# Combine weights turned four tiles at once, multiplied in 32-row products in plain float32; nine weight pieces held early instead of seven

**Trace summary.** One profiled execution on the slowest core, in us unless ns is written; L12 is line 12 of the kernel. 1 busy time (PEld: TensorE's weight loads), 2 busy tenths in 40 slices (PEclk: granted clock), 3 DMA queues, 4 the chain that ended last, 5 costly groups with the idle time before them and its releaser, 6 DMA issues.

```text
span 527.4 us, 15890 instructions
## 1 busy us (share of the span) xinstructions
PE 509.8 (97%) x6610; PEld 387.0 (73%) x6610; DVE 445.0 (84%) x828; ACT 401.3 (76%) x778; POOL 0.2 (0%) x4
## 2 busy tenths in 40 slices
PE   8899999999999999999999999999999999999983
PEld 7667877877787778778777877787787777645543
DVE  5898999999999999999999999999999999642143
ACT  1878989888988898898889888988988898512032
POOL 0000000000000000000000000000000000000000
PEclk9999999999999999999999999999999999999996
DMA  8983275335122311312131322113122227999997
GB/s 346 416 334 119 64 262 180 121 105 181 43 93 70 103 43 62 101 57 87 62 103 43 88 74 78 68 62 102 58 87 61 83 81 289 412 408 409 408 410 298
DMA packets 23400, 85.31 MB, mean 162 GB/s; under 512 B 2593, under 2 KB 2721, under 8 KB 21409
## 3 DMA queue, kind: packets, MB, share of 16 engines
q1 hardware_dynamic: 23184, 84.09, 43.6%
q10 hardware_dynamic: 144, 0.20, 0.1%
HBM read 77.99 MB, written 6.29 MB: 160 GB/s over the span
## 4 chain that ended last, share of the span: by engine, by line
PE 89%; DMA 4%; ACT 2%; SPq 1%; DVE 1%; issue 1%; ACTq 0%
PE hb L409 18%; PE hb L411 17%; PE hb L410 17%; PE gb L339 9%; PE sl L456 4%; PE at L339 4%; PE mb L433 4%; PE at L386 3%; PE at L362 3%; DMA place<-w 2%; DMA g<-w_in 2%; PE at L599 1%; PE hb L599 1%; PE mb L441 1%; PE hb L345 1%; ACT w_hi L835 1%
## 5 line engine op out<-in xcount | busy, mean ns | idle before, releaser
L409 PE MATMUL hb<-w_hi,x_hi 128*128 128x512 f32 x384 | 162.6, 423 | 1.1 <-DVE x_lo L922 1.1
L411 PE MATMUL hb<-w_hi,x_lo 128*128 128x512 f32 x384 | 151.9, 396 | 0.0
L410 PE MATMUL hb<-w_lo,x_hi 128*128 128x512 f32 x384 | 151.3, 394 | 0.0
L716 ACT ACTIVATE hs<-hb 128x512 f32<-128x512 f32 x96 | 57.2, 596 | 48.0 <-PE hb L411 46.8
L411 PEld LDWEIGHTS hb<-w_hi,x_lo 128*128 128x128 f32 x384 | 72.2, 188 | 17.8
L409 PEld LDWEIGHTS hb<-w_hi,x_hi 128*128 128x128 f32 x384 | 72.2, 188 | 15.4 <-issue 1.4
L410 PEld LDWEIGHTS hb<-w_lo,x_hi 128*128 128x128 f32 x384 | 72.5, 189 | 11.9
L931 DVE SCALAR_TENSOR_TENSOR qq<-h,few,ab 128x512 f32<-128x512 f32 x96 | 71.9, 749 | 10.6 <-ACT h L718 10.4
L936 DVE SCALAR_TENSOR_TENSOR tt<-tt,cst,hs 128x512 f32<-128x512 f32 x96 | 72.2, 752 | 3.4
L723 ACT ACTIVATE qq<-qq,few 128x512 f32<-128x512 f32 x96 | 70.2, 732 | 5.8 <-DVE qq L931 4.4
L946 DVE SCALAR_TENSOR_TENSOR g<-tt,cst,qq 128x512 f32<-128x512 f32 x96 | 71.5, 747 | 2.3 <-ACT qq L727 0.2
(11 more groups left out here) (154 smaller groups left out, 548.1 us busy)
## 6 DMA issues: line engine op xcount, KB each, us to landing
place<-w SPq DMA_DIRECT2D x60, 512.0 KB, 10.3
v_in<-v_windows SPq DMA_DIRECT2D x24, 520.0 KB, 3.8
kw<-k_windows SPq DMA_DIRECT2D x24, 512.0 KB, 4.6
qT<-q_t SPq DMA_DIRECT2D x24, 256.0 KB, 2.7
wout<-w_out_t SPq DMA_DIRECT2D x4, 1024.0 KB, 14.7
wout<-w_out SPq DMA_DIRECT2D x4, 1024.0 KB, 6.7
g<-w_in SPq DMA_DIRECT2D x3, 1024.0 KB, 10.5
out_dram<-o_c SPq DMA_DIRECT2D x6, 512.0 KB, 4.9
```

Source lines behind the costliest of these rows:

```text
L409: mm(o, x_hi[:, p, xs], w_hi[:, f, kd, :], start=kd == 0, stop=False)
L410: mm(o, x_hi[:, p, xs], w_lo[:, f, kd, :], start=False, stop=False)
L411: i = mm(o, x_lo[:, p, xs], w_hi[:, f, kd, :], start=False, stop=kd == KD - 1)
```

**Old kernel.**

- time, median of 3: 527.86 us (527.72 to 528.7)
- time of the profiled execution: 529.32 us
- span of the profiled execution: 527.4 us
- TensorE busy (matmul): 509.8 us, 97%
- VectorE, ScalarE busy: 445.0 us (84%), 401.3 us (76%)
- DMA: 85.31 MB; HBM read 77.99 MB, written 6.29 MB
- expert weight loads: `place<-w` x60 of 512.0 KB
- ScalarE idle before the copy `hs<-hb` (96 times): 48.0 us, 46.8 of it for TensorE
- shares of the chain that ended last: PE 89%, DMA 4%, ACT 2%, the rest under 2% each

**Computes.**

```python
# 1: per head, 32 queries against 8 memory keys and a window of 56-key slots: softmax(q k^T / 8) v
# 2: rational activation
h = x @ w_in                                   # 3072x512 @ 512x2048
P = a[0] + a[1] * h + a[2] * h2 + a[3] * h3
Q = 1.0 + np.abs(b[0]) * np.abs(h) + np.abs(b[1]) * h2
g = P / (Q + 1e-06);  x = g @ w_out            # 2048x512
# 3: soft mixture
logits = x @ phi                               # 3072 x 32 slots
d = softmax(logits, over tokens);  slot_input = d.T @ x
slot_out[e] = maximum(slot_input[e] @ w1[e], 0) @ w2[e]    # w1 8x512x1024, w2 8x1024x512
c = softmax(logits, over slots);   out = c @ slot_out      # 3072x32 @ 32x512
```

**Modification.** The combine weights of four tiles of one parity (tiles 8a+m, +2, +4, +6) are put side by side as 128 columns and turned in one transpose, six in all in place of 48 products, with no high and low parts. The slot rows stand four times, once per 32 rows, in plain float32; a tile's product takes 32 rows of both. The order within a group of four pairs is: the first tile of each of the four pairs, then the second of each. Both halves of the columns now use five PSUM banks. The buffers `qq` and `pT` and one of two `ab` are gone (`q` is written over `h2`, `pT` over `sc`), and the region for early pieces grows from seven to nine; the places to be used again are 41 instead of 39.

```diff
-        pT = sb("pT", [P, HP * P])
-        ab = sb("ab", [P, 2, 512])
+        ab = sb("ab", [P, 512])
-        qq = sb("qq", [P, 2, 512])
-        early = sb("early", [P, 7168])
+        early = sb("early", [P, 9216])
+        pT = sc[:, :, :, :].rearrange("p a b c -> p (a b c)")
-        c_hl = gT[:, 4:16, :].rearrange("p a (t h s) -> p (a t) h s", h=2, s=NS)
+        c_all = gT[:, 4:10, :].rearrange("p a b -> p (a b)")
-        EARLY, ATT, WF, LATE, LEFT_G, TMP = 7, 3, 16, 2, 2, 5
+        EARLY, ATT, WF, LATE, LEFT_G, TMP = 9, 3, 16, 2, 2, 3
-        spots += [in_wout + QB * i for i in range(4)]
+        spots += [in_wout + QB * i for i in (0, 1, 2, 3, 6, 7)]
-                if n < 6:
+                if n < 7:
                     for i in range(2 * (n - 2), min(2 * n - 2, EARLY)):
                         load_quarter(i // 4, i % 4)
...
             def combine_turns():
-                pe.wait_ge(comb_step, 8)
-                for j in range(N // 4):
...
-                    for m in range(4):
-                        x = c_hl[:, 4 * j + m, :, :].rearrange("p a b -> p (a b)")
-                        for r in (slice(0, 2 * NS), slice(2 * NS, 4 * NS)):
-                            i = mm((gb, mb)[j % 2][r, m * P:m * P + P], x, ident[:, :], start=True, stop=True)
-                    i.then_inc(cT_psum, 1)
+                pe.wait_ge(comb_step, 7)
+                pe.wait_ge(hT_act, 1)
+                for m in range(4):
+                    i = transpose(gb[:, m * P:m * P + P], c_all[:, m * P:m * P + P])
+                i.then_inc(cT_psum, 1)
+                pe.wait_ge(hT_dve, 1)
+                for m in range(2):
+                    i = transpose(mb[:, m * P:m * P + P], c_all[:, (4 + m) * P:(5 + m) * P])
+                i.then_inc(cT_psum, 1)
...
             def combine(ch):
-                for j in range(PAIRS):
...
-                    for m in range(2):
-                        i = mm(o_bank[ch][j % len(o_bank[ch])][:, HC * m:HC * m + HC], cT4[:, 2 * j + m, :], s4[:, cs],
-                               start=True, stop=True)
-                    i.then_inc(o_psums, 1)
+                nb = len(o_bank)
+                for a in range(PAIRS // 4):
+                    for m in range(2):
+                        for r in range(4):
+                            j = 4 * a + r
...
+                            rows = slice(NS * r, NS * r + NS)
+                            i = mm(o_bank[j % nb][:, HC * m:HC * m + HC], cT[rows, 2 * a + m, :], s_rows[rows, cs],
+                                   start=True, stop=True)
+                            if m == 1:
+                                i.then_inc(o_psums, 1)
...
             def hidden_reads(b, t, f):
-                need(act, q_done, m - 1)
                 A(hs[:, e, :], hb[:, e, :], ACT.Copy).then_inc(h_copied, 1)
-                A(ab[:, e, :], hb[:, e, :], ACT.Abs, scale=bc[:, 0:1])
+                need(act, q_done, m)
+                A(ab[:, :], hb[:, e, :], ACT.Abs, scale=bc[:, 0:1])
+                need(act, g_done, m - 1)
                 A(h2[:, e, :], hb[:, e, :], ACT.Square).then_inc(h_read, 1)
...
                 act.wait_ge(rep_psum, ch + 1)
-                A(s4[0:64, cs], mb[0:64, cs], ACT.Copy).then_inc(s4_act, 1)
+                A(s_rows[:, cs], mb[:, cs], ACT.Copy).then_inc(s_kept, 1)
...
-                V.tensor_copy(s_hi[64:128, cs].bitcast(f32r), mb[64:128, cs]).then_inc(s4_dve, 1)
-                dve.wait_ge(s4_dve, 2 * ch + 1)
-                V.tensor_tensor(s4[64:128, cs], mb[64:128, cs], s_hi[64:128, cs], ALU.subtract).then_inc(s4_dve, 1)
```

More of the change, by code:

```diff
@@ L90, in build @@
         so = g[:, 1, 0:512]
-        s_hi = g[:, 1, 512:1024]
         sip = g[:, 1, 1024:1536]
@@ L125, in build @@
         o_place = [nc.alloc_sbuf_tensor_at("o_a", [P, 8, 2 * HC], f32, offset=in_wout),
-                   nc.alloc_sbuf_tensor_at("o_b", [P, 4, 2 * HC], f32, offset=in_tmp + 2 * QB),
+                   nc.alloc_sbuf_tensor_at("o_b", [P, 4, 2 * HC], f32, offset=in_tmp + QB),
                    nc.alloc_sbuf_tensor_at("o_c", [P, 12, 2 * HC], f32, offset=in_early)]
@@ L132, in o_out @@
             return o_place[0][:, j, :] if j < 8 else o_place[1][:, j - 8, :]
-        cT4 = nc.alloc_sbuf_tensor_at("cT4", [P, N, P], f32r, offset=in_wout + 16 * QUARTER)
-        s4 = nc.alloc_sbuf_tensor_at("s4", [P, DM], f32r, offset=in_wout + 16 * QUARTER + 4 * N * P)
+        cT = nc.alloc_sbuf_tensor_at("cT", [P, N // 4, P], f32, offset=in_wout + 4 * QB)
+        s_rows = nc.alloc_sbuf_tensor_at("s_rows", [P, DM], f32, offset=in_wout + 4 * QB + N * P)
+        assert N * P + 4 * DM <= 2 * QB
         hb = ps("hb", [P, 2, 512])
@@ L143, in build @@
         sl = ps("sl", [P, 512])
-        o_bank = [[at[:, 0, :], at[:, 1, :], gb[:, :]], [at[:, 2, :], sl[:, :], at[:, 0, :], at[:, 1, :], gb[:, :]]]
+        o_bank = [at[:, 0, :], at[:, 1, :], gb[:, :], at[:, 2, :], sl[:, :]]
         h_banks = [hb[:, 0:2, :], at[:, 0:2, :]]
@@ L220, in build @@
         rep_psum = sem("rep_psum")
-        s4_act = sem("s4_act")
-        s4_dve = sem("s4_dve")
+        s_kept = sem("s_kept")
         o_psums = sem("o_psums")
@@ L311, in _ @@
                     sp.wait_ge(g_done, N * FC)
-                elif i == RING - 4 or i == RING - 2:
-                    sp.wait_ge(si_psum, (i - RING + 4) // 2 + 1)
+                elif RING - 6 <= i < RING and (RING - i) % 2 == 0:
+                    sp.wait_ge(si_psum, (1, 2, 4)[(i - RING + 6) // 2])
                 elif i >= RING:
@@ L606, in expert_turns @@
                     if grp:
-                        pe.wait_ge((cT_act, cT_dve)[half], N // 8)
+                        pe.wait_ge((cT_act, cT_dve)[half], 1)
                     for j in range(4):
@@ L648, in combine @@
                 cs = slice(HC * ch, HC * ch + HC)
-                pe.wait_ge(s4_act, ch + 1)
-                pe.wait_ge(s4_dve, 2 * ch + 2)
+                pe.wait_ge(s_kept, ch + 1)
                 if ch == 0:
                     pe.wait_ge(hT_act, 2)
-                for j in range(PAIRS):
[L654 to L659, removed]
-                    for m in range(2):
-                        i = mm(o_bank[ch][j % len(o_bank[ch])][:, HC * m:HC * m + HC], cT4[:, 2 * j + m, :], s4[:, cs],
-                               start=True, stop=True)
-                    i.then_inc(o_psums, 1)
+                    pe.wait_ge(cT_act, 1)
+                    pe.wait_ge(cT_dve, 1)
+                nb = len(o_bank)
+                for a in range(PAIRS // 4):
+                    for m in range(2):
+                        for r in range(4):
+                            j = 4 * a + r
+                            q = PAIRS * ch + (j - nb if j >= nb else -1)
+                            if m == 0 and q >= 0:
+                                pe.wait_ge((o_dve, o_act)[q % 2], q // 2 + 1)
+                            if m == 0 and q >= 1:
+                                pe.wait_ge((o_act, o_dve)[q % 2], (q + 1) // 2)
+                            rows = slice(NS * r, NS * r + NS)
[3 more added lines that the diff above has]
+                                i.then_inc(o_psums, 1)
             for kd in range(KD):
@@ L700, in pT_copy @@
                 need(act, o_psum, n)
-                A(pT[:, :], at[:, 2, :], ACT.Copy).then_inc(pT_sb, 1)
+                A(pT, at[:, 2, :], ACT.Copy).then_inc(pT_sb, 1)
             def x_high(b, t):
@@ L722, in inverse @@
                 act.wait_ge(q_done, m + 1)
-                A(qq[:, e, :], qq[:, e, :], ACT.Ln, bias=cq[:, 0:1]).then_inc(ln_done, 1)
+                A(h2[:, e, :], h2[:, e, :], ACT.Ln, bias=cq[:, 0:1]).then_inc(ln_done, 1)
             def inverse2(m, e):
                 act.wait_ge(ln_done, m + 1)
-                A(qq[:, e, :], qq[:, e, :], ACT.Exp, scale=-1.0).then_inc(r_done, 1)
+                A(h2[:, e, :], h2[:, e, :], ACT.Exp, scale=-1.0).then_inc(r_done, 1)
             def gT_copy(b, t, f):
@@ L869, in _ @@
                 if grp:
-                    act.wait_ge(cT_psum, N // 4)
+                    act.wait_ge(cT_psum, 2)
                 A(hT[grp][:, 0:4, :].rearrange("p a b -> p (a b)"), gb[:, :], ACT.Copy).then_inc(hT_act, 1)
-                for j in range(0, N // 4, 2) if grp == 0 else ():
-                    act.wait_ge(cT_psum, j + 1)
+                if grp == 0:
+                    act.wait_ge(cT_psum, 1)
                     act.wait_ge(si_psum, FC)
-                    A(cT4[:, 4 * j:4 * j + 4, :].rearrange("p a b -> p (a b)"), gb[:, :], ACT.Copy).then_inc(cT_act, 1)
+                    A(cT[:, 0:4, :].rearrange("p a b -> p (a b)"), gb[:, :], ACT.Copy).then_inc(cT_act, 1)
             for ch in range(2):
@@ L882, in _ @@
                     act.wait_ge(o_psums, q + 1)
-                    A(o_out(ch, j), o_bank[ch][j % len(o_bank[ch])], ACT.Copy).then_inc(o_act, 1)
+                    A(o_out(ch, j), o_bank[j % len(o_bank)], ACT.Copy).then_inc(o_act, 1)
         @block.vector
```

(23 more changed lines are left out.)

**Forecast.** From about 442 us to the end the kernel was taken as bound by DMA, not TensorE. 527.86 - 2.56 (bytes) - 0.3 (earlier first store) = 525.0 us, range 524.0 to 526.6.

**After the run.** The kernel now needs 0.68% less time.

The changed kernel takes 524.71 us (median of 4, 524.49 to 524.81) against 527.93 us of the kernel before (527.72 to 528.7, 4 runs on the same chip): a ratio of 0.9932, 95% interval 0.9918 to 0.9946. Its profiled execution took 524.7 us with a span of 522.9 us. That of the kernel before took 529.32 us, 1.4 us above its own median, so the two spans (527.4 and 522.9 us) differ by more than the times do.

What follows compares the result with a forecast made beforehand.

Steps and rivals of the forecast that it cites:

- The bytes: After the loop: two more pieces held early take 2 x 524,288 bytes out of the full DMA stretch, saving 2.56 us.
- The turns: Combine weights on TensorE: 96 products, 6.4 us busy, shrink to six transposes; some 5 us less, counted as nothing.
- The slot rows: Behind the last weights: the low part goes, so the first store could be issued some 0.3 us before 516.0.
- The products: Combine products: if four row groups overlap, four pairs take 0.9 us against 1.7 us at the pace of before.
- The rival for slower: Combine: row groups do not overlap, half the columns takes 10.3 us instead of 5.2; about 531 us; chance of slower 0.09.
- The loop: Loop time stays: its new waits for `q` and `g` are fulfilled before ScalarE comes to them.

**Why the prediction was right, and where its reasons were wrong.**

The prediction was 525.0 us, within 524.0 to 526.6, and the kernel took 524.71 us, 0.9932 of the kernel before. The main cause of the gain is the two pieces of 512 KB that are held early, which need not be brought after the loop; but they pay only because the turns (the transposes of the combine weights on TensorE) became short as well. With nine pieces and the old combine the ratio was 0.9996, with the new combine and seven pieces 1.000, with nine pieces, the old products and only a third of the old turns 0.994. Neither part alone gains anything that can be told; together they gain 3.2 us. The prediction had the first part and its size, and put the second at nothing; that the change contained both is to that extent luck.

**The bytes: right, also in size.** The prediction took 1.05 MB at 410 GB/s, 2.56 us, off the time. The profiled executions bear this out. In windows of 2 us from 500 us on, let idle time be the missing part of the DMA share times the window, and the end of DMA the start of the last windows, which are not full, plus their shares times their lengths; a share above 1 counts as full:

| kernel | DMA ends | idle | difference |
|---|---|---|---|
| before (7 held) | 525.2 | 1.2 | 524.0 |
| seven held | 528.8 | 4.7 | 524.1 |
| seven held, idle products in TensorE's waits | 524.4 | 0.3 | 524.1 |
| after (9 held) | 521.5 | 0.2 | 521.3 |
| nine held, old combine | 524.5 | 3.1 | 521.4 |
| nine held, idle products ahead of the new turns | 526.5 | 4.6 | 521.9 |
| nine held, second half's products held back | 523.8 | 2.7 | 521.1 |
| nine held, short old turns | 521.4 | 0.5 | 520.9 |

The windows of the kernel before from which its line comes, and those of the kernel after:

```profile
512.00:514.00 2.00, 0.94 (x10) 0.30 (x2) 0.89 (x2) 0.38 (x1) 0.00 (x0) 1.00 0.98 410
514.00:516.00 2.00, 1.42 (x9) 1.45 (x10) 1.35 (x4) 0.60 (x1) 0.00 (x0) 0.81 0.85 360
516.00:518.00 2.00, 2.00 (x11) 2.00 (x10) 1.68 (x3) 1.37 (x3) 0.00 (x0) 0.50 0.78 301
518.00:520.00 2.00, 1.17 (x7) 0.96 (x6) 1.47 (x3) 1.55 (x3) 0.00 (x0) 0.84 0.81 315
...
524.00:526.00 2.00, 0.00 (x0) 0.00 (x0) 0.00 (x0) 0.00 (x0) 0.00 (x0) 0.50 0.56 223
```

```profile
510.00:512.00 2.00, 1.53 (x19) 1.16 (x18) 0.30 (x1) 0.60 (x2) 0.00 (x0) 1.00 0.98 406
512.00:514.00 2.00, 1.65 (x17) 1.06 (x16) 1.20 (x3) 1.03 (x3) 0.00 (x0) 1.00 0.94 391
...
520.00:522.00 2.00, 0.00 (x0) 0.00 (x0) 0.00 (x0) 0.00 (x0) 0.00 (x0) 0.50 0.74 301
```

The last column has two levels, 524.0 to 524.1 with seven pieces held and 520.9 to 521.9 with nine, so the second holds to about 1 us; between the kernel before and after they are 2.7 us apart. The rest of each kernel's end is time in which DMA had nothing to do.

**The turns: wrong.** The prediction said that the 5 us of TensorE which the short turns give back lead only to a longer wait for weights, "so I count nothing". With seven pieces they do: TensorE waited 4.0 us for weights, and the ratio was 1.000. With nine it is false: in the kernel after TensorE waits for weights 0.75 us before stage 13 of the 16 stages of the expert layers, and about 0.3 us at the last ones, where the kernel before waited 0.5 us. Putting 5.2 us of idle products in front of the new turns took the ratio from 0.9932 to 1.002, some 4.6 us. The kernel before had TensorE waiting for its last weights for only 0.5 us: a full DMA and a TensorE that is nearly as late. Taking 2.56 us off DMA alone makes TensorE the later one. With nine pieces and the old combine the second half's outputs came only 0.6 us sooner (first store at 515.43 us for 516.00), and DMA was dry for 3.1 us in all (0.03 of it busy from 514 to 516 us). The total came out near 525 us because the change shortened both; the sum did not know that it needed the turns. The profile before had the warning: from 500 to 511 us TensorE was busy 10.07 of 11 us.

**The slot rows: a term of 0.3 us that measured 0.06.** The prediction gave 0.3 us to the missing low part of the slot rows, by an earlier first store. From the last weights to the first store of the second half it took 4.82 us before (511.18 to 516.00) and 4.76 us after (507.69 to 512.45). The products did start sooner, 2.85 us behind the last weights instead of 3.40 (510.54 and 514.58), but the new order does the first tile of four pairs before the second of any, so that the first copy out starts 1.16 us behind the first product (511.70) instead of 0.51 us (515.09). What was won on the slot rows was mostly lost on the order. What makes up the rest of the 3.2 us beyond the 2.6 us of bytes is, as far as the profiles show it, some of the idle DMA of before (1.2 us, against 0.2 after); how much of it an ordinary execution had, and not just the profiled one, stays open.

**The products: overlap right, the comparison wrong.** The rival for slower was that products on four row groups do not overlap, at 531 us. They do: in the kernel after the instruction into bank `gb` comes every 0.21 us (511.06, 511.28, 511.49), with one for each of the four row groups in that time, though a single one lasts 0.37 us. Four pairs took 0.97 us (510.54 to 511.51), near the predicted 0.9. The Trainium skill ("TensorE: Matmul & The Clock Gate", "Measured speedup vs the span model") gives 3.07 times for four row tiles of 512 columns. Here the gain is larger, by an estimate from this case's rows: the idle products on all 128 rows, 128 columns each, came every 0.12 us (46 in 5.40 us), which makes 0.23 us for 256 columns, and four row groups did 256 columns each in 0.21 us, about four times.

But the 1.7 us that four pairs were said to need before came from a row that mixes the first half, at the full clock, with the second, mostly at half clock. At the full clock four old products started within 0.57 us (503.08 to 503.65), and eight new ones within 0.97 us, nearly the same pace. With its waits for banks the first half is even longer in the new order: stage 14 of the expert layers, which follows it on TensorE, began 5.65 us behind its first product (499.15 to 504.80) where it was 4.80 us (503.08 to 507.88). The kernel with nine pieces, the old products and short turns, at 0.994, shows that the new products gain nothing that can be told.

**The loop: right.** The prediction let the loop's time stand, with the new waits for `q` and `g` fulfilled before ScalarE comes to them. Between 20 and 430 us ScalarE waits for `q` ahead of `ab` once, for 0.6 us, and never for `g` ahead of `h2`; the end of the loop came 0.18 us later.

**What to carry to other kernels.**

A transfer stream that is full to the end does not mean that the engine beside it is free. Look at how long the engine waited for its last load (0.5 us here): once fewer bytes have gained that much, the engine is the later one. A kernel balanced like this has to be shortened on both sides at once, and each half of such a change, tried alone, looks worthless (0.9996 and 1.000 here, 0.9932 together). Count the stores too: here the first half's stores bridge the chain from the last weights to the next output, and what holds up those outputs shows as dry DMA.

**What the runs showed of the hardware.**

The granted clock of TensorE fell from 2.4 to 1.2 GHz in the tail of some executions and at different places: from about 515 us in the kernel before, behind a stretch with 0.94 us busy of 2; from about 500 us in the changed kernel with seven pieces held, behind a stretch with 4.56 us busy of 8; at about 511 us with the second half's products held back, inside a wait of 2.4 us without a matmul that began at 509.7 us; and at 508 us with idle products ahead of the turns, behind windows with 1.65 and 1.64 us busy of 2. The kernel after had two windows of 1.65 and 1.64 us too, at 500 to 504 us, and stayed at the full clock. The old products started 0.12 us apart at the full clock (four from 511.75 to 512.22 us, with nine pieces and short old turns) and 0.21 us apart at half (two from 516.30 to 516.73 us in the kernel before), so a pace must be read together with the clock of its stretch.

From the end of DMA to the end of the span it took 0.9 us (seven pieces held; products held back) to 2.3 us (seven pieces held, idle products in the waits); nothing in the traces explained the difference.
